# A fused convolution and two feed-forward layers: issue orders with equal products in longer runs, and weights loaded several rows to a partition

**Profiler page.** One profiled execution on the slowest core, in us unless ns is written; L12 is line 12 of the kernel. 1 busy time (PEld: TensorE's weight loads), 2 busy tenths in 40 slices (PEclk: granted clock), 3 DMA queues, 4 the chain that ended last, 5 costly groups with the idle time before them and its releaser, 6 DMA issues.

```text
span 1425.5 us, 21190 instructions
## 1 busy us (share of the span) xinstructions
PE 1380.0 (97%) x7352; PEld 1241.8 (87%) x7352; DVE 1229.6 (86%) x1570; ACT 1101.2 (77%) x1500; POOL 472.3 (33%) x310
## 2 busy tenths in 40 slices
PE   7799999989999999999999999999999999999999
PEld 6798988978888888898888888888898888889988
DVE  6999999979898898989989898898989989898621
ACT  5888989968888787877878888787877878887521
POOL 5755160070522507034070522507033070520000
PEclk8999999999999999999999999999999999999999
DMA  8300010010010101001010010101001010000000
GB/s 200 91 28 32 1 43 1 1 43 1 1 43 0 42 0 31 11 0 42 0 42 0 0 42 0 42 0 31 10 0 42 0 42 0 11 1 1 12 12 11
DMA packets 13332, 32.43 MB, mean 23 GB/s; under 512 B 1646, under 2 KB 8172, under 8 KB 13288
## 3 DMA queue, kind: packets, MB, share of 16 engines
q1 hardware_dynamic: 12552, 31.65, 7.5%
q10 hardware_dynamic: 736, 0.20, 0.1%
HBM read 25.55 MB, written 6.29 MB: 22 GB/s over the span
## 4 chain that ended last, share of the span: by engine, by line
PE 72%; DVE 15%; issue 5%; POOL 4%; ACT 2%; DMA 1%; SPq 0%; DVEq 0%; ACTq 0%; POOLq 0%
PE dn L1064 29%; PE bank L1053 8%; PE bank L1054 8%; PE bank L1055 8%; PE bank L1059 8%; PE bank L1058 8%; DVE den L952 4%; DVE num L957 3%; DVE num L963 2%; DVE num L941 2%; DVE glu L1016 1%; DVE num L944 1%; PE dn L1103 1%; POOL conv L691 1%; POOL up_bl L621 1%
## 5 line engine op out<-in xcount | busy, mean ns | idle before, releaser
L1064 PE MATMUL dn<-dn_w,num 128*128 128x192 f32 x1920 | 344.8, 327 | 0.0
L1064 PEld LDWEIGHTS dn<-dn_w,num 128*128 128x128 f32 x1920 | 321.4, 190 | 13.7 <-DVE num L963 1.0
L766 ACT ACTIVATE den<-bank,coef 128x512 f32<-128x512 f32 x256 | 175.2, 684 | 108.3 <-PE bank L1059 100.6
L1064 PE MATMUL dn<-dn_w,glu 128*128 128x192 f32 x1440 | 256.2, 326 | 0.0
L1064 PEld LDWEIGHTS dn<-dn_w,glu 128*128 128x128 f32 x1440 | 239.6, 189 | 9.3
L1016 DVE TENSOR_TENSOR glu<-glu,bank 128x512 f32<-128x512 f32 x192 | 130.7, 680 | 99.9 <-PE bank L1059 99.6
L834 ACT ACTIVATE glu<-bank 128x512 f32<-128x512 f32 x192 | 114.9, 600 | 110.8 <-PE bank L1059 102.3
L957 DVE SCALAR_TENSOR_TENSOR num<-num,coef,seed 128x1024 f32<-128x1024 f32 x128 | 178.4, 1402 | 24.8 <-ACT seed L789 24.2
L768 ACT ACTIVATE num<-bank,coef 128x512 f32<-128x512 f32 x256 | 198.7, 776 | 0.0
L941 DVE TENSOR_TENSOR num<-num,bank 128x512 f32<-128x512 f32 x256 | 173.8, 679 | 25.1 <-ACT num L768 24.9
L942 DVE SCALAR_TENSOR_TENSOR den<-den,coef,bank 128x512 f32<-128x512 f32 x256 | 189.2, 739 | 0.0
(11 more groups left out here) (207 smaller groups left out, 2428.6 us busy)
## 6 DMA issues: line engine op xcount, KB each, us to landing
x_in<-in_x_dram SPq DMA_DIRECT2D x14, 960.0 KB
out_dram<-y_out SPq DMA_DIRECT2D x15, 384.0 KB, 5.7
w_blk<-in_weight_gen_dram SPq DMA_DIRECT2D x14, 112.0 KB, 2.0
dn_w<-in_moe_w_out_dram SPq DMA_DIRECT2D x1, 1536.0 KB, 19.5
dn_w<-in_moe_w_out_dram SPq DMA_DIRECT2D x1, 1152.0 KB, 9.0
glu<-in_moe_w_gate_dram SPq DMA_DIRECT2D x1, 768.0 KB, 22.7
stage<-in_moe_w_gate_dram SPq DMA_DIRECT2D x2, 384.0 KB, 10.0
stage<-in_moe_w_val_dram SPq DMA_DIRECT2D x1, 768.0 KB, 12.9
```

Of the source, the lines that this page charges most:

```text
L766: act.activation(chunk(den, c % 8), h, ACT.Abs, scale=B_RAW[:, 1:2])
L1064: done = pe.matmul(banks[:, j // 2, j % 2 * D:(j % 2 + 1) * D], acts[:, j * P:(j + 1) * P], w, start=first and j % 2 == 0, stop=last, skip ...
```

**Starting point.**

| | us |
|---|---|
| time, median of 3 | 1428.12 |
| the profiled execution's own time | 1427.33 |
| its span | 1425.5 |
| PE busy / weight loads busy | 1380.0 / 1241.8 |
| VectorE / ScalarE / GpSimd busy | 1229.6 / 1101.2 / 472.3 |
| PE busy in each of the stretches 450 to 535, 535 to 620, 620 to 705 (85 us each) | 83.5 |
| VectorE, ScalarE, GpSimd busy in such a stretch | 76.5, 68.0, 29.5 |
| PE busy in the first 14 us, then in 14 to 22, 22 to 30, 30 to 38, 38 to 46, 46 to 54, 54 to 62, 62 to 70 | 10.0, 5.7, 4.2, 7.9, 6.0, 6.6, 6.2, 4.5 |
| DMA engines' busy share in 14 to 22, 30 to 38, 46 to 54, 54 to 62 | 0.93, 0.84, 0.42, 0.00 |

**Reference program.**

```python
# 1: a causal convolution with softmaxed taps, per head
w = exp(weight_gen - max); w = w / (sum(w) + 1e-09)
out = einsum('bshk,bskhg->bshg', w, x_unf)          # x_unf: the last 7 tokens
# 2: a rational activation, 192 -> 2048 -> 192
h = x @ w_in
P = a[0] + a[1]*h + a[2]*h**2 + a[3]*h**3
Q = 1.0 + abs(b[0])*abs(h) + abs(b[1])*h**2
x = (P / (Q + 1e-06)) @ w_out
# 3: a gated layer behind an RMS norm, 192 -> 1536 -> 192
xn = x / sqrt(mean(x*x) + 1e-06) * rms_g
g = xn @ w_gate
y = (g * sigmoid(g) * (xn @ w_val)) @ w2_out
```

**Patch.** All issue orders, of the opening and of the loop, are new, with the bank tables that go with them (of these only TensorE's loop is shown). The loop keeps its 72 TensorE steps, but it changes between first-layer products and the float32 steps (down and transposes) 10 times where it changed 42 times; the opening does so 44 times instead of 110. In the loop four waits of GpSimd are gone, which held parts of its convolution until VectorE had reached certain steps. The second-layer weights are loaded with 2, 6, 8 (first) and 12 (second) consecutive rows to a partition instead of one row of 768 bytes each; the first-layer weights' columns are read with a matching stride when their high and low parts are made, so that features keep their order. Two first-layer weight parts are issued from ScalarE's queue behind the first exponential, x's remaining rows of block 0 are issued right behind the second logits, and VectorE no longer waits for rms_g there.

```diff
PE_PROGRAM = program("""
-down2 0 2, down2 1 2, gate 4 2, value 3 2, down2 2 2, xpose 0 0, xpose 1 0, down1 8 1, down1 9 1, up1 0 0,
-gate 5 2, up1 1 0, up1 2 0, down1 10 1, up1 3 0, up1 4 0, down1 11 1, gate 6 2, down2 3 2, gate 7 2, value 4 2,
-down1 12 1, up1 5 0, down1 13 1, value 5 2, down1 14 1, up1 6 0, up1 7 0, down1 15 1, gate 8 2, down2 4 2,
-value 6 2, down2 5 2, value 7 2, value 8 2, gate 9 2, up1 8 0, down2 6 2, gate 10 2, down2 7 2, up1 9 0,
-value 9 2, down1 0 0, up1 10 0, value 10 2, up1 11 0, gate 11 2, down1 1 0, down1 2 0, value 11 2, xnx 0 1,
-down2 8 2, down2 9 2, xnx 1 1, up1 12 0, down2 10 2, down2 11 2, up1 13 0, down1 3 0, up1 14 0, down1 4 0,
-gate 0 1, down1 5 0, down1 6 0, value 0 1, gate 1 1, value 1 1, up1 15 0, down1 7 0, gate 2 1, value 2 1,
-gate 3 1,
+down1 7 1, xpose 0 0, xpose 1 0, down2 2 2, down1 8 1, down1 9 1, down2 3 2, up1 0 0, up1 1 0, down1 10 1,
+down1 11 1, up1 2 0, value 4 2, gate 5 2, up1 3 0, gate 6 2, up1 4 0, gate 7 2, up1 5 0, up1 6 0, value 5 2,
+down1 12 1, down1 13 1, down1 14 1, down1 15 1, up1 7 0, value 6 2, up1 8 0, up1 9 0, gate 8 2, value 7 2,
+down2 4 2, down2 5 2, down1 0 0, down1 1 0, down2 6 2, down2 7 2, value 8 2, gate 9 2, gate 10 2, gate 11 2,
+value 9 2, value 10 2, value 11 2, up1 10 0, up1 11 0, up1 12 0, down1 2 0, down1 3 0, xnx 0 1, down1 4 0,
+down2 8 2, xnx 1 1, down2 9 2, down2 10 2, down2 11 2, down1 5 0, up1 13 0, gate 0 1, gate 1 1, value 0 1,
+gate 2 1, gate 3 1, value 1 1, value 2 1, up1 14 0, value 3 1, up1 15 0, gate 4 1, down2 0 1, down2 1 1,
+down1 6 0,
 """)
 
...
 PE_OPENING = opening("""
...
         LOWS = 2 + 2 * (len(PIECES) - UP1_PIECES)
-        DOWN = [(w_out.rearrange("(k p) d -> p k d", p=P), dn1_w), (w2_out.rearrange("(k p) d -> p k d", p=P), dn2_w)]
+        GROUPS1, GROUPS2 = ((0, 2), (2, 6), (8, 8)), ((0, N2),)
+        DOWN = [(w_out, dn1_w, GROUPS1), (w2_out, dn2_w, GROUPS2)]
+
+        def piece(n, part=None):
+
+            _, staged, high, low = PIECES[n]
+            number = GROUPS1[n // 2][1] if n < UP1_PIECES else N2
+            c = slice(0, number) if part is None else slice(part * number // 2, (part + 1) * number // 2)
+            return (staged.rearrange("p (q c) -> p c q", c=number)[:, c, :],
+                    *(t.rearrange("p (c q) -> p c q", q=P)[:, c, :] for t in (high, low)))
 
         def chunk(ring, n, width=1):
...
+        def load_part(eng, n):
+            src, staged = PIECES[n][0:2]
+            for part, ap in enumerate(src):
+                rows = slice(part * P // len(src), (part + 1) * P // len(src))
+                eng.dma_start(staged[rows], ap).then_inc(piece_in[n], 16)
+
         block = ctx.enter_context(nc.Block())
 
         @block.sync
         def _(sp):
             def load_piece(n):
-                src, staged = PIECES[n][0:2]
-                for part, ap in enumerate(src):
-                    rows = slice(part * P // len(src), (part + 1) * P // len(src))
-                    sp.dma_start(staged[rows], ap).then_inc(piece_in[n], 16)
-
+                load_part(sp, n)
+
+            def load_down(n):
+                src, dst, groups = DOWN[n]
+                for c, number in groups:
+                    rows = src[c * P:(c + number) * P, :].rearrange("(q c) d -> q (c d)", c=number)
+                    sp.dma_start(dst[:, c:c + number, :].rearrange("p c d -> p (c d)"), rows).then_inc(down_in[n], 16)
 
             def load_own(miss):
                 sp.dma_start(x_in[:, miss * D:XW], x_rows[:, 0:XW - miss * D]).then_inc(x_in_ready, 16)
...
             sp.dma_start(x_in[:, HALO * D:(HALO + 2) * D], x_rows[:, 0:2 * D]).then_inc(x_in_ready, 16)
             load_before(HALO, (HALO // 2, HALO), halo_near)
             load_before(HALO, (0, HALO // 2), halo_far)
-            for n in range(2):
-                load_piece(n)
+            load_piece(0)
+            load_piece(2)
             load_logits(1)
-            for n in range(2, 4):
-                load_piece(n)
             sp.dma_start(x_in[:, (HALO + 2) * D:XW], x_rows[:, 2 * D:SLOTS * D]).then_inc(own_b, 16)
             for n in range(4, UP1_PIECES):
                 load_piece(n)
-            src, dst = DOWN[0]
-            sp.dma_start(dst[:, :, :], src).then_inc(down_in[0], 16)
+            load_down(0)
             for n in range(UP1_PIECES, len(PIECES) - 1):
                 load_piece(n)
             sp.wait_ge(tap0, K)
...
             sp.wait_ge(xt_ready, 2)
             load_piece(len(PIECES) - 1)
             sp.dma_start(w_blk[:, :], w_rows[:, 2 * SLOTS * HK:3 * SLOTS * HK]).then_inc(wgen_in, 16)
-            src, dst = DOWN[1]
-            sp.dma_start(dst[:, :, :], src).then_inc(down_in[1], 16)
+            load_down(1)
 
             def load(i):
 
...
                         step, number, of = PSUM_READ_BEHIND[name, n, blk]
                         done, often = STEP[step]
                         pool.wait_ge(done, of * often + number + 1)
-                elif (name, n) == ("mul", 2):
-                    wait(pool, qy_ready, (blk - 2) * 8 + 7)
-                elif (name, n) == ("add", 2):
-                    wait(pool, py_ready, (blk - 2) * 8 + 8)
-                elif (name, n) == ("add", 3):
-                    wait(pool, qy_ready, (blk - 1) * 8 + 1)
-                elif (name, n) == ("add", 4):
-                    wait(pool, act_ready, (blk - 1) * 8 + 2)
 
 
             def half_low(_, n):
-                piece = 4 + n if n < 2 else UP1_PIECES + (n - 2) // 2
-                cols = slice(0, F1 - LATE) if n < 2 else slice(n % 2 * F2 // 2, (n % 2 + 1) * F2 // 2)
-                pool.wait_ge(whi, piece + 1)
+                number = 4 + n if n < 2 else UP1_PIECES + (n - 2) // 2
+                pool.wait_ge(whi, number + 1)
                 while_reading_psum("low", n, 0)
-                pool.tensor_tensor(PIECES[piece][3][:, cols], PIECES[piece][1][:, cols], PIECES[piece][2][:, cols],
-                                   ALU.subtract).then_inc(wlo, 1)
+                staged, high, low = piece(number, None if n < 2 else n % 2)
+                pool.tensor_tensor(low, staged, high, ALU.subtract).then_inc(wlo, 1)
 
             def third_low():
 
                 pool.wait_ge(whi, 4)
-                pool.tensor_tensor(PIECES[3][3], PIECES[3][1], PIECES[3][2], ALU.subtract).then_inc(wlo3, 1)
+                staged, high, low = piece(3)
+                pool.tensor_tensor(low, staged, high, ALU.subtract).then_inc(wlo3, 1)
 
             def peak_taken_off(blk, _):
                 while_reading_psum("less", 0, blk)
...
 
             def piece_high(_, n):
                 act.wait_ge(piece_in[n], 16 * len(PIECES[n][0]))
-                act.activation(PIECES[n][2], PIECES[n][1], ACT.Copy).then_inc(whi, 1)
+                staged, high, _ = piece(n)
+                act.activation(high, staged, ACT.Copy).then_inc(whi, 1)
 
             def x_high(blk, part):
                 wait(act, h_ready, blk * 16)
...
                     act.activation(pairs(x_b)[0:DB, :, 0, :], last[0:DB], ACT.Copy)
                     act.activation(pairs(x_b)[0:DB, :, 1, :], last[DB:P], ACT.Copy).then_inc(xt_hi, 1)
 
-            exponentials(0, 0)
             act.dma_start(A_RAW, a.partition_broadcast(P)).then_inc(small_in, 16)
             act.dma_start(B_RAW, b.partition_broadcast(P)).then_inc(small_in, 16)
-            g_col = rms_g.rearrange("(d o) -> d o", o=1)
-            act.dma_start(G_A, g_col[0:DA, :]).then_inc(small_in, 16)
-            for half in range(2):
-                act.dma_start(coef[half * DB:(half + 1) * DB, 13:14], g_col[DA:D, :]).then_inc(small_in, 16)
+            exponentials(0, 0)
+            for n in (1, 3):
+                load_part(act, n)
             for n in range(3):
                 piece_high(0, n)
             x_high(0, 0)
             piece_high(0, 3)
+            g_col = rms_g.rearrange("(d o) -> d o", o=1)
+            act.dma_start(G_A, g_col[0:DA, :]).then_inc(gain_in, 16)
+            for half in range(2):
+                act.dma_start(coef[half * DB:(half + 1) * DB, 13:14], g_col[DA:D, :]).then_inc(gain_in, 16)
             act.wait_ge(coefs, 2)
 
             def linear(blk, c):
...
                 if at_half(blk):
                     rows = bank_of("xnx", blk, part)
                     last = rows[:, 2 * P:3 * P]
+                    if part == 0:
+                        act.wait_ge(gain_in, 16 * 3)
                     act.activation(xn_ah[:, half_tokens(part)], rows[:, 0:HALF], ACT.Copy, scale=G_A)
                     act.activation(pairs(xn_b)[0:DB, part, 0, :], last[0:DB], ACT.Copy, scale=G_B[0:DB])
                     act.activation(pairs(xn_b)[0:DB, part, 1, :], last[DB:P], ACT.Copy, scale=G_B[DB:P]).then_inc(xn_hi, 1)
...
 
             def piece_low(n):
                 dve.wait_ge(whi, n + 1)
-                dve.tensor_tensor(PIECES[n][3], PIECES[n][1], PIECES[n][2], ALU.subtract).then_inc(wlo0, 1)
+                staged, high, low = piece(n)
```

(66 more changed lines are left out.)

146 lines of the change are left out of this document (58 added, 88 removed), and 5 rows, old and new, of the table BEFORE.

**After the run.** The kernel needs nearly the same time, 0.42% more.

The changed kernel takes 1434.13 us (1430.33 to 1435.03, 8 runs), the kernel before 1427.88 us beside it: ratio 1.0042, 95% interval 1.0031 to 1.0052. It is slower by 6 us. Its profiled execution took 1434.96 us, with a span of 1433.1 us.

What follows compares the result with a forecast made beforehand. TensorE was taken as the bound. Savings of 16 us in the loop, about 1 us from fewer opening changes and 2 us from earlier x and larger rows, less 4 us for GpSimd, gave 1413 us (1400 to 1430 in 8 of 10).

Steps and rivals of the forecast that it cites:

- 2 us from the earlier x and larger rows: Opening: x arriving earlier and larger weight rows save 2 us, where 6.4 us of waits for x stood.
- 1 us from fewer changes: Opening: fewer changes between kinds of product save about 1 us.
- GpSimd's low parts: Opening: after DMA, until about 46 us, GpSimd's making of low parts sets the time; the change doesn't shorten it.
- The loop's gain: Loop: less idle time and fewer changes of kind save 1.3 us an iteration, 16 us over 12 iterations.
- 1.0 us of it from idle time: Loop: of about 1.5 us an iteration that TensorE waits, 1.0 us is saved.
- The wait for x: Loop: TensorE's wait for the last part of a block's x, 7.4 us over 11 occasions, should go.
- The bank wait: Loop: TensorE's wait for a bank VectorE still reads, 9.4 us over 12 occasions, may shrink or move.
- Fewer changes between kinds of product: Loop: 16 pairs of changes fewer, at 0.01 to 0.03 us a pair, save about 0.3 us an iteration.
- The 4 us set against GpSimd's freed steps: Deduction of 4 us because GpSimd, now running freely beside VectorE, may slow it.
- The way named for a slower end: Loop: long product runs fill four banks, adding net 1 us of waits an iteration, 1440 us; slower overall had chance 0.20.

**Why the prediction was wrong.**

The prediction was 1413 us, 15 us faster; the kernel became 6 us slower. The main cause is the opening's new way of loading the weights. With all orders of the kernel before and the new loads (and the small moves in ScalarE's and VectorE's opening that go with them), the kernel took 1442.1 us against 1427.5 us, 14.6 us more. Under the new orders undoing the loads took the kernel from ratio 1.0042 to 0.9969, 10 us, and these 10 us all lie in the first 90 us: TensorE was busy there for 62.0 us, and for 71.8 us with the old loads.

- **"2 us from the earlier x and larger rows" is the step that failed.** The sum put the opening at 2 us (and 1 us from fewer changes) to the good. It took larger rows for a gain, gave the second queue and the strided reads no term, and held that GpSimd's low parts are not made shorter, where they became longer (2.19 us instead of 1.82 us for 768 columns). Measured, the loads cost 10 us there. ScalarE's rounding of 1536 columns read at a step of 12 elements takes 3.0 us instead of 1.5 us, of 768 columns at a step of 6, 1.54 us instead of 0.84 us. At a step of 2 (256 columns) it stays at 0.43 us. With the reads made contiguous and all else as changed the kernel took 1425.1 us, ratio 0.9991 instead of 1.0042, which is 7 us less. The Trainium skill, page "SBUF — State Buffer", section "Door 1: The DMA port swizzle", states that SBUF has lines of 16 bytes, that two accesses to a line are enough for full speed and that each access that crosses to a new line pays. By that rule a step of 2 float32 values is free and 6, 8 or 12 are not, and the trace agrees.
- **The second queue delayed what it was to speed up.** The fourth weight part, which TensorE's second product needs, was rounded at 25.88 us instead of 15.78 us. Put back on the first queue it came at 17.24 us and the kernel took 1426.9 us, 7 us less. The other part on that queue, the second, was rounded at 15.16 us instead of 9.15 us, and the rounding of x stands behind it in ScalarE's order: TensorE's first product started at 19.67 us instead of 15.49 us. This cost appears only beside grouped rows: with single rows and contiguous reads the second queue changed nothing (ratios 0.9970 and 0.9969). The landing times agree; no run here shows a packet's turn itself. Grouped rows gained nothing by themselves (0.9967 against 0.9969), and the DMA engines' rate was no higher with them (212 against 220 GB/s from 2 to 40 us).
- **The loop's gain was right in kind, too large in size.** Predicted were 1.3 us an iteration; the period fell from 85.53 to 84.70 us, 0.83 us, or 10 us over twelve. The sum had 1.0 us of it from idle time, and 0.63 us came. The wait for x (0.67 us) went as forecast. The bank wait stayed, at 0.73 us instead of 0.78 us, and is now for another step of VectorE, the gated product.
- **Fewer changes between kinds of product saved nothing that can be shown.** The 0.3 us an iteration was read from hundredths of a microsecond in the timeline. The rest of the period's fall, 0.2 us, is busy time of TensorE (84.03 to 83.83 us), but one pause fewer can do that too, since the matmul behind a pause is listed with 0.50 us instead of 0.39 us (new orders, old loads). With three quarters of the columns of GpSimd's convolution left out, TensorE's loop had next to no waits, and there the old order with 42 changes had a period of 83.48 us and the new one with 10 changes 83.76 us.
- **The 4 us set against GpSimd's freed steps were put at the wrong place.** The four waits taken from GpSimd held nothing: without them the kernel before took 1427.3 us, as with them. That 4 us is near what was lost is luck. The cost is in the opening's order. With the old loads, the new orders gained 10 us in the loop and 4 us in all, so about 6 us were lost before it (3 us by the spans of single profiles). From 90 to 270 us VectorE was busy for 176.3 of 180 us, and its three operations with two SBUF inputs took 1.53, 1.35 and 1.43 us instead of 1.35, 1.31 and 1.32 us because GpSimd ran beside them for 29.8 us instead of 22.6 us. They took 6.2 us more in all. When most of GpSimd's columns were left out, TensorE's lag in that stretch fell from 6.7 to 1.4 us; up to 2 us of the opening's loss may be the order itself.
- **The way named for a slower end** was four banks that fill up in long runs and 1 us more of such waits an iteration. It did not happen: the one bank wait that is left, 0.73 us an iteration, is no longer than before.

The sum as measured: 10 us gained in the loop, about 6 us lost in the opening's order, and 10 us lost in the loads under the new orders (ratio 1.0042 against 0.9969): 6 us slower, as measured. The clock has a small part in it at most. TensorE, busy for 0.21 us from 22 to 30 us, had a granted clock of 0.50 there (its level of 1.2 GHz) where the kernel before had 0.88, but in the first 90 us it was busy at that level for 15.7 us, for 16.4 us in the kernel before and for 12.8 us with the new orders and the old loads. Half of the last difference, about 1.5 us by this estimate, is what it can be of the loads' 10 us.

Undoing the loads and keeping the orders gives 1423.4 us, undoing only rows and reads 1422.4 us, 0.3% under the kernel before.

**What to carry to other kernels.**

Price both ends of a layout: a DMA that gets longer rows can be paid for by every compute instruction that reads its partner with a step, and in an opening where that instruction feeds TensorE the reading is what counts. A part that is needed first belongs in the queue whose order you control; a second queue gave it no precedence here, and the part came the later the larger the rows beside it were. Where an engine off the critical path shares SBUF with one on it, test its cost by taking work out of it, not by reading its busy share: here half of GpSimd's work cost 24 to 34 us, and an order improved against one wait moved the loop onto another.

**What the runs showed of the hardware that was not expected.**

VectorE's operation with two SBUF inputs of 1024 columns took 1.2 us alone and up to 2.86 us beside a GpSimd sum, while its operations that read one input from PSUM kept 0.68 to 0.74 us with and without GpSimd. The Trainium skill, page "SBUF — State Buffer", section "SBUF: two separate sides", calls the pair of ports that the two engines share an exclusive lock, taken by a VectorE operation with two SBUF inputs against a GpSimd operation that reads SBUF; the durations agree with that. GpSimd pays for a step too: its subtraction of 768 columns took 1.82 us contiguous and 2.19 us with one input at a step of 6; VectorE's went from 0.96 to 1.52 us. TensorE goes from fp32r matmuls of 512 columns to float32 ones of 192 columns and back without a price that these traces can show: sixteen float32 matmuls and the first matmul of the product behind them take 2.47 + 0.36 us, against 2.60 + 0.23 us where no kind changes.
